# Diagonals and query-key products dealt anew among the engines in the beginning of an attention and two-expert kernel

### What does this kernel compute?

```python
def _attn_ref(r, k, v, w, u):
    for t in range(S):
        cur = einsum('bhd,bhe->bhde', u[None] * kt, vt)
        y[:, :, t] = einsum('bhd,bhde->bhe', rt, state + cur)
        state = wt[:, :, :, None] * state + einsum('bhd,bhe->bhde', kt, vt)
    return y

def _moe_ref(x, w_in, w_out):          # x: 3072 x 384, w_in: 384 x 2048
    h = x @ w_in
    return (h * np.clip(h + 3.0, 0.0, 6.0) / 6.0) @ w_out

def _moe2_ref(x, w_in, w_out):
    h = x @ w_in
    return (h * (1.0 / (1.0 + np.exp(-h)))) @ w_out
```

### What does the change do?

The products of queries and keys of batches 0 and 1 are made by VectorE after its forward scan; those of batches 2 and 3 stay on GpSimd, which now also waits on `rt_done` and `own_full` of the batch before. The diagonals are made by ScalarE: eight activations of 128x128 a batch, each the identity times one column of `own`. The fourth x has a bank of its own (bank 5, one of the first scores). The order of ScalarE's and TensorE's pieces and the numbers of filling products change with it.

```diff
--- before.py
+++ after.py
@@ -142,6 +142,7 @@
         run_banks = [[att[0], att[1], att[0], att[1] if b else att[2], att[2]] for b in range(B)]
         first_scores = [bank[5:7], bank[0:2]]
         first_outer, first_keys, first_x, first_sums = bank[2], bank[3], bank[4], bank[7]
+        last_x = first_scores[0][0]
         acc2 = bank[2:6]
 
 
@@ -349,17 +350,9 @@
             def first_products(b):
                 rk, w, v = firsts[b]
                 pool.wait_ge(first_rk_loaded[b], 16)
-                if b > 0:
-                    pool.wait_ge(own_full, b)
+                pool.wait_ge(own_full, b)
+                pool.wait_ge(rt_done, b)
                 nc.gpsimd.tensor_tensor(rk_prod, rk[:, 0], rk[:, 1], ALU.mult).then_inc(prod_done, 1)
-
-            def first_diagonal(b):
-                pool.wait_ge(own_done, b + 1)
-                if b >= 2:
-                    pool.wait_ge(y_full, b - 1)
-                nc.gpsimd.affine_select(out=a_sets[b % 2], in_=own.unsqueeze(2).to_broadcast([P, H, C]),
-                                        compare_op=ALU.is_equal, fill=0.0, base=0, pattern=[[0, H], [1, C]],
-                                        channel_multiplier=-1).then_inc(diag_done, 1)
 
             def decayed_keys(b, a, c):
                 m = b % 2
@@ -402,11 +395,8 @@
                 old_diagonal_read(b, a, c)
                 own_diagonal(b, a, c)
 
-            first_products(0)
-            for b in range(1, B):
+            for b in range(2, B):
                 first_products(b)
-                first_diagonal(b - 1)
-            first_diagonal(B - 1)
             for b in range(B):
                 unit(b, 0)
             with pool.Fori(1, STEPS - 1) as c:
@@ -449,6 +439,14 @@
                     act.wait_ge(diag_done, b)
                 nc.scalar.copy(own.rearrange("p (q i) -> p i q", q=2),
                                first_sums[:, 0:H].rearrange("p (i q) -> p i q", q=2)).then_inc(own_done, 1)
+
+            def first_diagonal(b):
+                act.wait_ge(own_done, b + 1)
+                if b >= 2:
+                    act.wait_ge(y_full, b - 1)
+                for h in range(H):
+                    last = nc.scalar.activation(a_sets[b % 2][:, h, :], ident[:, :], ACT.Copy, scale=own[:, h:h + 1])
+                last.then_inc(diag_done, 1)
 
             def keys_kept(b, a, keys, values, loaded, count):
                 act.wait_ge(kt_turned, a + 1)
@@ -516,22 +514,26 @@
 
             first_own(0)
             first_keys_kept(0)
+            first_diagonal(0)
             first_state(0)
             first_own(1)
             first_keys_kept(1)
+            first_diagonal(1)
             first_state(1)
+            xhi(0, 0, 0, first_x)
             first_own(2)
-            xhi(0, 0, 0, first_x)
             first_keys_kept(2)
+            first_diagonal(2)
             first_state(2)
             first_own(3)
             xhi(1, 1, 0, first_x)
+            first_diagonal(3)
+            first_keys_kept(3)
             whi(0)
-            first_keys_kept(3)
+            xhi(2, 2, 0, first_x)
             first_state(3)
-            xhi(2, 2, 0, first_x)
+            xhi(3, 3, 0, last_x)
             whi(1)
-            xhi(3, 3, 0, first_x)
             whi(2)
             for j in range(2):
                 tile(j, j, ACT.Relu)
@@ -630,6 +632,11 @@
                 rk, w, v = firsts[b]
                 scan(b, w, first_w_loaded[b], 16)
                 forward(b, w)
+                if b < 2:
+                    dve.wait_ge(first_rk_loaded[b], 16)
+                    if b == 1:
+                        dve.wait_ge(own_full, 1)
+                    nc.vector.tensor_tensor(rk_prod, rk[:, 0], rk[:, 1], ALU.mult).then_inc(prod_done, 1)
                 dve.wait_ge(prod_done, b + 1)
                 nc.vector.tensor_tensor(rk[:, 1], rk[:, 1], segs(back)[:, :, 1:SEG], ALU.mult).then_inc(kt_done, 1)
                 dve.wait_ge(fwd_done, b + 1)
@@ -694,7 +701,7 @@
             first_mask(3)
             xlo(2, 2, 0, first_x)
             wlo(0)
-            xlo(3, 3, 0, first_x)
+            xlo(3, 3, 0, last_x)
             wlo(1)
             gated(0, 0, 1.0, ALU.min)
             glo(0, 0)
@@ -933,10 +940,10 @@
                 outer(b, firsts[b][2], first_outer)
 
             def first_values(b):
-                if b > 0:
+                if 0 < b < B - 1:
                     pe.wait_ge(xlo_done, b)
                 pe.wait_ge(masked, 2 * b + 2)
-                from_scores(b, b, firsts[b][2], a_sets[b % 2], first_x, True)
+                from_scores(b, b, firsts[b][2], a_sets[b % 2], first_x if b < B - 1 else last_x, True)
 
             pe.wait_ge(filled, 1)
             even, odd = first_scores[0][0], first_scores[1][0]
@@ -946,21 +953,20 @@
             first_turn(0)
             first_raw_scores(0)
             first_outer_product(0)
+            spin_matmuls(odd, 3)
             first_own(1)
-            spin_matmuls(odd, 2)
             first_turn(1)
-            spin_matmuls(odd, 1)
             first_raw_scores(1)
             first_outer_product(1)
+            first_values(0)
             first_own(2)
-            first_values(0)
-            spin_matmuls(even, 3)
+            spin_matmuls(even, 1)
             first_turn(2)
             first_raw_scores(2)
             first_outer_product(2)
             first_own(3)
             first_values(1)
-            spin_matmuls(odd, 2)
+            spin_matmuls(odd, 3)
             first_turn(3)
             first_raw_scores(3)
             first_outer_product(3)
@@ -968,7 +974,7 @@
             pe.wait_ge(own_done, B)
             spin_matmuls(first_sums, 1)
             first_values(3)
-            spin_matmuls(first_sums, 2)
+            spin_matmuls(first_sums, 4)
             pe.wait_ge(added, 2 * B)
             pe.wait_ge(xlo_done, B)
             for j in range(2):
```

### What did one profiled run look like?

One profiled execution on the slowest core, in us unless ns is written; L12 is line 12 of the kernel. 1 busy time (PEld: TensorE's weight loads), 2 busy tenths in 40 slices (PEclk: granted clock), 3 DMA queues, 4 the chain that ended last, 5 costly groups with the idle time before them and its releaser, 6 DMA issues.

```text
span 905.3 us, 15000 instructions
## 1 busy us (share of the span) xinstructions
PE 895.0 (99%) x5688; PEld 743.6 (82%) x5688; DVE 470.6 (52%) x695; ACT 318.0 (35%) x539; POOL 137.2 (15%) x141
## 2 busy tenths in 40 slices
PE   8999999999999999999999999999999999999998
PEld 6778888888888888888888788888888888888897
DVE  8888756746565674666354633342433333342423
ACT  2644333333333332333345532333332232233222
POOL 6053323413321341333000000000000000000000
PEclk9999999999999999999999999999999999999999
DMA  8253141130213112111203000100200200200201
GB/s 266 95 175 106 45 115 58 58 102 12 68 45 103 56 57 77 46 57 46 105 35 105 35 1 1 29 7 1 35 0 0 35 0 0 35 0 0 36 1 35
DMA packets 44753, 47.12 MB, mean 52 GB/s; under 512 B 33584, under 2 KB 34736, under 8 KB 44720
## 3 DMA queue, kind: packets, MB, share of 16 engines
q1 hardware_dynamic: 44720, 46.66, 18.3%
HBM read 41.93 MB, written 4.72 MB: 52 GB/s over the span
## 4 chain that ended last, share of the span: by engine, by line
PE 90%; issue 4%; DVE 3%; POOL 1%; ACT 1%; DMA 0%; SPq 0%; DVEq 0%; ACTq 0%; POOLq 0%
PE bank L786 14%; PE bank L787 14%; PE bank L788 14%; PE bank L810 13%; PE bank L811 13%; PE bank L812 13%; PE bank L841 2%; PE bank L861 2%; PE bank L869 1%; PE bank L822 1%; PE bank L824 1%; PE bank L823 1%; PE bank L850 1%; PE bank L833 1%; DVE w_lo L600 1%
## 5 line engine op out<-in xcount | busy, mean ns | idle before, releaser
L786 PE MATMUL bank<-x_hi,w_hi 128*128 (+1 forms) x576 | 226.5, 393 | 0.2 <-issue 0.2
L787 PE MATMUL bank<-x_lo,w_hi 128*128 (+1 forms) x576 | 224.4, 390 | 0.0
L788 PE MATMUL bank<-x_hi,w_lo 128*128 (+1 forms) x576 | 224.3, 389 | 0.0
L432 ACT CAST g_hi<-g 128x512 fp32r<-128x512 f32 x192 | 119.2, 621 | 286.6 <-PE bank L812 230.9
L810 PE MATMUL bank<-g_hi,w_hi 128*128 128x512 f32 x528 | 206.3, 391 | 1.1 <-ACT x L497 0.6
L812 PE MATMUL bank<-g_hi,w_lo 128*128 128x512 f32 x528 | 205.6, 389 | 0.0
L811 PE MATMUL bank<-g_lo,w_hi 128*128 128x512 f32 x528 | 205.4, 389 | 0.0
L589 DVE TENSOR_TENSOR g<-g,bank 128x512 f32<-128x512 f32 x96 | 66.0, 687 | 231.4 <-ACT g L426 231.4
L596 DVE TENSOR_TENSOR g_lo<-g,g_hi 128x512 fp32r<-128x512 f32 x192 | 141.3, 736 | 1.0 <-ACT g_hi L432 1.0
L786 PEld LDWEIGHTS bank<-x_hi,w_hi 128*128 128x128 f32 x576 | 108.1, 188 | 24.8 <-issue 0.6
L788 PEld LDWEIGHTS bank<-x_hi,w_lo 128*128 128x128 f32 x576 | 108.1, 188 | 22.7
(11 more groups left out here) (95 smaller groups left out, 678.0 us busy)
## 6 DMA issues: line engine op xcount, KB each, us to landing
unit_in<-rkv_tm SPq DMA_DIRECT2D x20, 576.0 KB, 6.4
unit_in<-rk_fm SPq DMA_DIRECT2D x22, 448.0 KB, 4.0
unit_in<-w SPq DMA_DIRECT2D x9, 768.0 KB, 4.4
x<-w SPq DMA_DIRECT2D x7, 768.0 KB, 8.3
unit_in<-w_fm SPq DMA_DIRECT2D x23, 226.2 KB, 4.5
out<-tmp SPq DMA_DIRECT2D x60, 64.0 KB, 2.2
x<-rk_fm SPq DMA_DIRECT2D x2, 448.0 KB, 9.0
out<-tmp SPq DMA_DIRECT2D x4, 192.0 KB, 1.9
```

The lines of the kernel that those rows point to most:

```text
L432: nc.scalar.copy(g_hi[:, p, :], g[:, p, :]).then_inc(ghi_done, 1)
L786: nc.tensor.matmul(h_ps[j % 2][:, :], wh, xh, start=k == 0, stop=False)
L787: nc.tensor.matmul(h_ps[j % 2][:, :], wh, xl, start=False, stop=False)
L788: last = nc.tensor.matmul(h_ps[j % 2][:, :], wl, xh, start=False, stop=k == KT - 1)
```

### What were the times without the change?

| | us |
|---|---|
| median of 3 runs | 905.99 (905.17 to 906.41) |
| the profiled execution, its own time | 907.0 |
| its span in the profile | 905.3 |
| TensorE (PE) busy | 895.0 (99%) |
| VectorE (DVE) busy | 470.6 (52%) |
| ScalarE (ACT) busy | 318.0 (35%) |
| GpSimd (POOL) busy | 137.2 (15%) |
| first product of the dense layers starts | 35.26 |
| TensorE's waits behind that, to the end, together | 2.1 |
| decayed keys (L634) of batches 0 and 3 on VectorE | 0.69 and 1.51 |
| ScalarE's copy of 128x128 (L463), of a weight chunk 128x1536 (L444) | 0.30, 1.48 |

### Faster or slower?

The kernel now needs 0.51% less time.

The kernel after takes 901.85 us (median, 901.47 to 904.18) against 906.03 us for the kernel before, both measured again side by side; the ratio is 0.9949 with a 95% interval of 0.9939 to 0.9960. It is faster by 0.5%, as forecast (902.0 us). The first dense product starts at 30.46 us instead of 35.26, 4.80 us earlier, and the span falls by the same 4.8 us (905.3 to 900.5): from that product to the end both kernels take 870.0 us.

A forecast was written before the change was run, and what follows sets the result against it. The prediction took VectorE to bound the kernel before the first expert product at 35.26 us, TensorE after it. Its terms, 5.4+0.5-0.6-1.3 = 4.0 us, put that product near 31.3 us and the total at 902.0 us, range 900.5 to 904.2.

The forecast's parts named there:

- VectorE bounded the beginning of the kernel before: Before the first expert product at 35.26 us, the chain of waits runs through VectorE's scans, products and masks.
- The 5.4 us of stretched rows: VectorE rows stretched while GpSimd multiplies or builds diagonals, 5.4 us in all; nearly all expected back.
- products beside the masks would disturb little: GpSimd's last two products move beside VectorE's masks, with nearly all of the 5.4 us expected back.
- The first product 0.5 us earlier: First product, 2.28 us on GpSimd, becomes 0.69 on VectorE behind the forward scan; VectorE goes on about 0.5 us earlier.
- the second 0.6 us dearer: The second product, moved to VectorE, adds 0.6 us there.
- 1.3 us charged to ScalarE's queue at the end: Two x_hi copies, fourth state and two weight copies queue ahead of the last x_lo: 1.3 us, after the own bank's overlap.
- Diagonal blocks of 0.25 us, 2.0 us a batch: Eight ScalarE blocks a batch at 0.25 us each, 2.0 us a batch, mostly fitting but delaying the x_hi copies.
- a risk at the start of the stream: Lowered TensorE clock there, plus ScalarE blocks of 0.5 us or more: unchanged or up to 907 us; same 0.08, slower 0.04.

### Why was the prediction right?

**The main cause.** In the kernel before, VectorE ran the beginning almost without a pause, and GpSimd's products and diagonals, which read SBUF, made its two-input scans and products wait. Nearly all of those waits are gone. The traces of before and after differ by 5.06 us at the end of the last mask (31.79 and 26.73 us), and the VectorE rows give it term by term: the forward scan of batch 1 fell from 1.90 to 1.23 us, its queries' product from 1.76 to 0.69, the decayed keys of batches 1, 2 and 3 from 1.51, 2.73 and 1.51 to 0.69, 0.67 and 0.67, together 5.46 us; the first product, on VectorE, let the keys start 0.48 us earlier; the second cost 0.70 us; one scan grew by 0.19 us. 5.46 + 0.48 - 0.70 - 0.19 = 5.05 us. With four selects of the diagonals' size put back on GpSimd, read by nobody, the kernel took 905.52 us instead of 901.85 (its ratio to the kernel before was 0.9983, not 0.9949), and its VectorE rows were 2.94 us longer; its two runs at a mean granted clock of 1.000 took 903.8 and 903.9 us, where those of the kernel after took 901.5 to 902.2, so the loss is not the clock's alone; with four memsets of that size, which read nothing, it took 902.28 us and no row was stretched by them; with the real diagonals back on GpSimd, and the filling products of the kernel after kept, it took 905.21 us. The Trainium skill, SBUF — State Buffer, Who interferes with whom, states that a VectorE instruction with two SBUF inputs contends with a GpSimd instruction that reads SBUF, not with one that only writes, and that the second to start waits for the first. The traces agree: 2.10 us for a scan beside a select, 1.23 us beside a memset.

**That VectorE bounded the beginning of the kernel before.** Right. From 3.87 us to the last x_lo VectorE waited only 1.09 us for GpSimd's first product and 0.54 us for an x_hi. With three more filling products in it, which held the granted clock at 1.00 where it had read 0.57, the ratio was 1.000 (0.999 to 1.001): TensorE's clock was not on the chain.

**The 5.4 us of stretched rows, to come back nearly whole.** Right, 5.46 us. That products beside the masks would disturb little was nearly right: 1.28 us on GpSimd and 1.35 us for two masks, as without it. The mask takes its scores from PSUM. But a product outlasts what is left of the masks when it begins late, and then holds the scan behind them: by 0.19 us in the kernel after, by 0.5 to 0.9 us in profiles of four variants of it, where it began at 13.6 to 13.9 us and not at 13.22. With GpSimd's products no longer held back until VectorE's queries' products are done, one of these took 1.76 us instead of 0.68, yet the runs of that kernel at a mean clock of 1.000 took 901.1 to 902.9 us, against 901.5 to 902.2 for the kernel after: the place beside the masks has no price of its own that the total shows.

**The first product 0.5 us earlier, the second 0.6 us dearer.** Measured 0.48 and 0.70. The moves matter little: with both products back on GpSimd the kernel took 901.77 us. What a product costs GpSimd depends on who starts first. It took 2.28 us when it began 0.01 us after the scan; where it began 0.02 us ahead, it took 1.27 us and the scan 2.33.

**1.3 us charged to ScalarE's queue at the end.** This term was mis-sized, and it took the wrong path. From the end of the last mask to the end of the last x_lo the kernel before took 3.37 us and the kernel after 3.63, so 0.26 us was lost. The prediction put two x_hi, the fourth state and two weight copies ahead of the last x_lo. In the program only one weight copy stands ahead of the last two x_hi and the other behind them, and ScalarE waited 0.22 and 0.62 us for TensorE ahead of these x_hi; the last x_lo followed directly on a weight's low part of 1.75 us on VectorE. ScalarE's queue did cost something, further up: its copy of the last keys stands behind the fourth diagonal (22.50 to 24.94 us), and TensorE waited 0.43 us for that copy before its last outer product:

```profile
25.51 0.56 PE L857 MATMUL bank<-unit_in,kt_tok 128*48 128x48 f32 x16 [0.43 <-ACT kt_tok L455]
```

So the third x_lo began 0.94 us behind the last mask and not 0.53, which lost 0.41 us; 0.15 came back because the last x_lo no longer waited for its x_hi. The own bank is part of it: with the fourth x in the shared bank the stream started about 0.5 us later by this stretch. With 0.26 for 1.3 the sum is 5.0 us, and the stream did start 4.80 us earlier, at 30.46 and not near 31.3. That the total of 902.0 hit 901.85 is in part luck: the start was forecast 0.8 us too late, and most of this was made up by the two medians of before and after differing by 4.2 us and not by 4.8; the medians' interval allows 3.6 to 5.5 us.

**Diagonal blocks of 0.25 us, 2.0 us a batch.** A little low: eight took 2.44 us, 0.305 each. No mask waited for a diagonal; their price is the 0.43 us above, by the copy that stands behind the fourth.

**What the prediction did not see.** It treated TensorE's clock only as a risk at the start of the stream. In the kernel after, the diagonals stand in ScalarE's queue behind keys that come from TensorE, so TensorE's pace has come onto the chain, and the numbers and places of its filling products set it. With the old ones put back the kernel took 904.64 us: TensorE stood idle 0.87 us, its granted clock read 0.50 at 14 to 16 us, and VectorE waited 2.6 us for x_hi, not 0.9, although its keys and queries products stayed short. So 2.8 of the 4.2 us (2.6 by the ratios) hang on them, while three more filling products in the kernel before, with its clock at 1.00, brought nothing. It is not the clock alone: the runs with the old filling products at a mean clock of 1.000 took 902.9 to 903.8 us, at least 0.6 us above the kernel after at that clock, and the old ones stand between TensorE's u product and the raw scores, where they took 2.25 us. The two are not separate sums: the shorter rows are the gain, and the filling products are the condition for keeping it with the new order.

### What carries over to other kernels?

Where VectorE bounds a stage, look for its rows that take longer than their siblings and lay GpSimd's rows beside them; give GpSimd's reading work to another engine, or place it beside VectorE work that reads PSUM, if that work is long enough to cover it. Then check which engine the moved work now waits behind: work taken to ScalarE behind TensorE's results puts TensorE's pace on the chain, its clock and its filling products alike, so put filling products where TensorE would wait anyway, not between its result and the engine that waits for it. Size a queue's delay by what stands ahead of each item that another engine needs, in the order of the program, not by all that the queue holds.

### What did the runs show of the hardware?

A stretched row is a whole instruction waiting, not a slower one: a scan of 1.23 us took 2.10 us around a select of 1.09 us. A short wait can cost several times itself where the granted clock falls behind it. With GpSimd's product moved beside VectorE's products, one row grew by 1.08 us, TensorE waited 1.10 us for it, the granted clock then read 0.50 (1.2 GHz) for about 6 us, and the stream started 4.4 us later than after (0.6 of it by a scan that another product held). Not every such gap does this: the kernel before waited 1.04 us at 27.3 us for its keys with the granted clock at 1.00 in that stretch and the next, and why one gap lowers the clock and another does not stays open here.

The clock need not fall in each execution either. Ten runs of that kernel fell into two groups, 901.1 to 902.9 us at a mean granted clock of 1.000 and 905.3 to 906.4 us at 0.994 to 0.996. Only one execution was profiled, of the second group, so that the gap parts them is likely and not shown; the kernel after had one of its seven runs at 0.996 (904.2 us) and the others at 0.999 or 1.000 (901.5 to 902.2 us).
